# Batch 0 of an attention and two-MLP kernel: a repeated program of one head for each engine

**Profiler page.** How to read it: one execution, slowest core, us unless ns; L and a number is a source line. 1 busy time by engine, 2 the same in 40 slices (tenths; PEclk the granted TensorE clock), 3 DMA queues, 4 the chain that set the end, 5 groups by cost and what they waited for, 6 DMA issues and landing times.

```text
span 1075.8 us, 20729 instructions
## 1 busy us (share of the span) xinstructions
PE 1036.8 (96%) x6960; PEld 980.8 (91%) x6960; DVE 700.1 (65%) x1622; ACT 598.4 (56%) x1213; POOL 574.0 (53%) x844
## 2 busy tenths in 40 slices
PE   5888889999999999999999999999999999999998
PEld 4878788999999999999999999999998999889997
DVE  6777777777767777777777542546658665775542
ACT  6566666766666666667666433343455445554432
POOL 6566667756657657657566421234445443444342
PEclk9999999999999999999999999999999999999999
DMA  6324231212212131211211021242213512231201
GB/s 185 96 75 127 80 76 40 50 50 49 47 52 57 30 80 29 62 47 37 61 43 45 23 80 37 75 149 79 66 52 100 175 46 72 79 126 51 80 20 58
DMA packets 112007, 74.97 MB, mean 70 GB/s; under 512 B 64544, under 2 KB 96288, under 8 KB 111904
## 3 DMA queue, kind: packets, MB, share of 16 engines
q1 hardware_dynamic: 111904, 73.66, 24.7%
HBM read 55.05 MB, written 9.44 MB: 60 GB/s over the span
## 4 chain that ended last, share of the span: by engine, by line
PE 86%; DVE 6%; issue 3%; ACT 3%; POOL 1%; DMA 0%; SPq 0%; DVEq 0%; ACTq 0%; POOLq 0%
PE acc_ps L664 19%; PE tr_ps L731 15%; PE sc_ps L758 11%; PE acc_ps L676 9%; PE acc_ps L646 6%; PE sc_ps L593 6%; PE acc_ps L758 5%; PE tr_ps L607 5%; PE acc_ps L696 4%; PE acc_ps L622 3%; DVE prob L1066 1%; DVE neg_max L1052 1%; DVE uo_lo L1189 1%; PE acc_ps L631 1%; PE acc_ps L648 1%
## 5 line engine op out<-in xcount | busy, mean ns | idle before, releaser
L1303 POOL TENSOR_SCALAR prob<-prob,row_inv,p_add 128x576 f32<-128x576 f32 (+1 forms) x160 | 133.4, 834 | 130.6 <-DVE row_inv L1081 130.6
L1362 POOL TENSOR_TENSOR g_lo<-gate,g_hi 128x384 fp32r<-128x384 f32 x96 | 103.3, 1086 | 106.1 <-ACT g_hi L964 106.1
L664 PE MATMUL acc_ps<-x_hi,w_hi 128*128 128x288 f32 x512 | 156.2, 305 | 3.2 <-POOL x_lo L1349 3.2
L664 PE MATMUL acc_ps<-x_lo,w_hi 128*128 128x288 f32 x512 | 150.9, 295 | 0.0
L664 PE MATMUL acc_ps<-x_hi,w_lo 128*128 128x288 f32 x512 | 150.9, 295 | 0.0
L1066 DVE SCALAR_TENSOR_TENSOR prob<-sc_ps,thresh,prob 128x576 f32<-128x576 f32 (+1 forms) x160 | 129.4, 808 | 19.8 <-ACT prob L806 19.7
L958 ACT ACTIVATE gate<-h_sb 128x384 f32<-128x384 f32 x96 | 50.5, 526 | 163.1 <-DVE h_sb L1203 163.1
L1052 DVE TENSOR_REDUCE neg_max<-sc_ps 128x1 f32<-128x576 f32 (+1 forms) x160 | 119.9, 749 | 21.8 <-PE sc_ps L593 21.8
L1203 DVE TENSOR_TENSOR h_sb<-tr_ps,part_sb 128x384 f32<-128x384 f32 x96 | 53.2, 554 | 120.9 <-PE tr_ps L731 120.8
L818 ACT CAST pt_hi<-tr_ps 128x512 fp32r<-128x512 f32 (+1 forms) x160 | 87.4, 546 | 69.4 <-PE tr_ps L607 68.4
L806 ACT ACTIVATE prob<-sc_ps,neg_max 128x576 f32<-128x576 f32 (+1 forms) x160 | 119.2, 745 | 12.1 <-DVE neg_max L1052 10.3
(11 more groups left out here) (130 smaller groups left out, 2866.3 us busy)
## 6 DMA issues: line engine op xcount, KB each, us to landing
w_f<-in_moe_w_in_dram SPq DMA_DIRECT2D x48, 256.0 KB, 4.4
wo_f<-in_moe_w_out_dram SPq DMA_DIRECT2D x24, 512.0 KB, 3.7
k_st<-k_st SPq DMA_DIRECT2D x62, 144.0 KB, 2.5
u_dram<-u_sb SPq DMA_DIRECT2D x32, 144.0 KB, 1.7
out_dram<-o_sb SPq DMA_DIRECT2D x18, 256.0 KB, 2.4
qk_nat<-in_q_dram SPq DMA_DIRECT2D x32, 128.0 KB, 2.1
qk_nat<-in_k_dram SPq DMA_DIRECT2D x32, 128.0 KB, 2.4
v_raw<-in_v_dram SPq DMA_DIRECT2D x32, 128.0 KB, 2.2
```

Source lines behind the costliest of these rows:

```text
L664: last = nc.tensor.matmul(acc[:, 0:HALF], w[:, kt, m * P:(m + 1) * P], x[:, kt, cols], start=(kt == 0 and w is hi and x is x_hi), stop=(kt ...
L1303: nc.gpsimd.tensor_scalar(p, p, row_inv[0:m, s % 2:s % 2 + 1], p_add[0:m, :], ALU.mult, ALU.add).then_inc(normed, 1)
L1362: nc.gpsimd.tensor_tensor(g_lo[g % 2][:, quarter, :], gate[:, quarter, :], g_hi[g % 2][:, quarter, :].bitcast(F32), ALU.subtract).then_inc ...
```

**Starting point.**

| | before |
|---|---|
| time, median of 3 (lowest to highest) | 1077.49 us (1077.14 to 1077.5) |
| the profiled execution: time, span | 1077.63 us, 1075.8 us |
| busy: TensorE, VectorE, ScalarE, GpSimd | 96%, 65%, 56%, 53% |
| TensorE busy, 25 to 50 us | 21.72 of 25 us |
| TensorE busy, 125 to 150 us | 20.88 of 25 us |
| TensorE busy, 200 to 225 us | 25.00 of 25 us |
| granted TensorE clock, mean over the span | 0.995 |

**Computes.**

```python
scores = (1/8) * q @ k^T                                  # q, k, v: (4, 8, 576, 64)
thresh = max(scores, axis=-1) - tau
scores = where(scores >= thresh, scores, -1e9)
attn = exp(scores - max(scores)); attn = attn / (sum(attn) + 1e-9)
x = (attn @ v) as (2304, 512)
x = ((x @ w1) * (x @ w2)) @ w3 @ w_out                    # w1, w2: (512, 1024); w3: (1024, 1024)
h = x @ w_in                                              # (2304, 2048)
out = (h * sigmoid(h)) @ w_out2                           # float32 throughout
```

**Modification.** In batch 0 the slot plan is gone. Every engine has a function of its own for the window, in which a loop over the heads repeats one fixed list of operations (tile numbers are relative to `at`, five times the head). The lists of the engines are ordered apart from each other. The jobs are put on the two banks by name, no longer in turn; both w34 jobs of a head use bank 0. A w34 job, 24 matmuls, is issued in two halves with other work between them. GpSimd's operation on a tile is cut into three (norm, rem_hi, rem_lo) that are placed one by one. The transposes of q and k go in the order qk, k, q, no longer q, k, qk. The lo parts of x for the first half of batch 0 go from GpSimd to VectorE (`dve_x_lo`). The loads of w3 and w_out change their order at the start, and k is swapped as soon as k and qk are read. The windows 1 to 3 and the second MLP keep their order of operations. The helpers that the lists call (`exp`, `pt`, `top`, `mask`, `norm`) call the same functions as before, for tiles that exist.

```diff
-    W34_FIRST = 2
-    W34_AT = {}
-    w34_todo = [("w3t", 0, 0), ("w3t", 0, 1)]
-    for n in range(KF):
-        for e in range(2):
-            w34_todo += [("w34", n, e)] + ([("w3t", n + 1, e)] if n < KF - 1 else [])
-    for s in range(W34_FIRST, SLOTS):
-        if w34_todo and (s == 2 or s % NT != 2 or w34_todo[0][0] == "w3t"):
-            W34_AT[s] = w34_todo.pop(0)
-    assert not w34_todo
-    W2_REST = max(W34_AT) + 1
...
+    def first_jobs():
+        jobs = [(("q", 0), 0), (("k", 0), 1), (("qk", 0), 0), (("w3t", 0, 0), 1)]
+        for h in range(-1, H):
+            if h >= 0:
+                jobs += [(("rem", h), 1)]
+            jobs += [(("qk", h + 2), 0), (("k", h + 2), 1), (("q", h + 2), 0)]
+            if h < H - 1:
+                jobs += [(("w3t", h + 1, 1), 1)]
+            if h >= 0:
+                jobs += [(("pv", h, 0), 0), (("pv", h, 1), 1)]
+            if h < H - 1:
+                jobs += [(("w34", h + 1, 0), 0), (("w34", h + 1, 1), 0)]
+            if h < H - 2:
+                jobs += [(("w3t", h + 2, 0), 1)]
+        return jobs
+    def bank_order():
+        yield 0, first_jobs()
+        for b in range(1, B):
+            yield b, [(job, n % 2) for n, job in enumerate(job for jobs in plans[b].values() for job in jobs)]
+        yield TAIL, [(job, n % 2) for n, job in enumerate(dense_jobs())]
+    turns, used = {}, [0, 0]
+    for b_of, jobs_of in bank_order():
+        for job_of, bank_of in jobs_of:
+            used[bank_of] += 1
+            turns[b_of, job_of] = (bank_of, used[bank_of])
...
+    def sp_first_window(sp):
+        sp_start(sp)
+        for h in range(LAST // NT + 1):
+            sp_swap_k(sp, 0, h + 1, [("k", h + 1), ("qk", h + 1)])
+            sp_until(sp, *ready(0, *head_jobs(h + 1)))
+            sp_load_qk(sp, h + 2)
+            if h > 0:
+                sp_load_next_v(sp, 0, h)
+            if h < H - 1:
+                sp_load_w3(sp, h + 1)
+            if h == 0:
+                sp_load_w(sp, 0)
+            if h < 2 * KX - 1:
+                sp_load_w(sp, h + 1)
+        sp_load_next_v(sp, 0, H + 1)
+        for e in range(2):
+            wait_job(sp, 0, ("w34", KF - 1, e))
+        sp.dma_start(w2_raw[:, KX - 1, FF // 2:FF], w2[(KX - 1) * P:KX * P, FF // 2:FF]).then_inc(w_landed[2 * KX], 16)
...
+    def pe_first_window(pe):
+        def scores(s):
+            if 2 <= s < SLOTS + FIRST + 2:
+                if s % NT == 0:
+                    wait_read(pe, 0, ("q", s // NT))
+                pe_scores(pe, 0, s)
+        def transpose(s):
+            if 0 <= s < SLOTS + FIRST - 2:
+                pe_transpose(pe, 0, s)
+        def job(*name):
+            if (0, name) in turns:
+                pe_job(pe, 0, name)
+        def w34(i, m, begin, end):
+            if i < KF:
+                pe_w34(pe, ("w34", i, m), begin, end)
+        for name in head_jobs(0):
+            pe_job(pe, 0, name)
+        pe_scores(pe, 0, 0)
+        pe_scores(pe, 0, 1)
+        job("w3t", 0, 0)
+        for h in range(-1, H):
+            at = (h + 1) * NT
+            transpose(at - 2)
+            job("rem", h)
+            scores(at + 2)
+            pe.wait_ge(qk_hi_made, 2 * (h + 3))
+            pe.wait_ge(qk_lo_made, 2 * (h + 3))
+            job("qk", h + 2)
+            transpose(at - 1)
+            job("k", h + 2)
+            job("q", h + 2)
+            scores(at + 3)
+            job("w3t", h + 1, 1)
+            transpose(at)
+            job("pv", h, 0)
+            scores(at + 4)
+            job("pv", h, 1)
+            w34(h + 1, 0, 0, KF // 2)
+            scores(at + 5)
+            w34(h + 1, 0, KF // 2, KF)
+            transpose(at + 1)
+            scores(at + 6)
+            transpose(at + 2)
+            w34(h + 1, 1, 0, KF // 2)
+            job("w3t", h + 2, 0)
+            w34(h + 1, 1, KF // 2, KF)
...
+    def act_first_window(act):
+        def exp(s):
+            if 0 <= s < SLOTS + FIRST + 1:
+                act_exp(act, 0, s)
+        def pt(s):
+            if 0 <= s < SLOTS + FIRST - 2:
+                act_pt_hi(act, 0, s)
+        def job(*name):
+            if (0, name) in turns and name[:2] not in head_jobs(0):
+                act_job(act, 0, name)
+        def split(h, n):
+            if 1 <= h < LAST // NT + 2:
+                act_split_qk(act, h, n)
+        def w(h, *parts):
+            for n in parts:
+                if n < len(w_pieces(h)):
+                    act_w_half(act, w_pieces(h)[n])
+        def x(h, *pairs):
+            if h == H:
+                for pair in pairs:
+                    act_x_hi(act, 0, pair, 0)
+        act_split_qk(act, 0, 0)
+        act_split_qk(act, 0, 1)
+        for name in head_jobs(0):
+            act_job(act, 0, name)
+        for h in range(-1, H + 1):
+            at = h * NT
+            split(h + 1, 1)
+            exp(at + 1)
+            job("w3t", h, 0)
+            job("w34", h - 1, 1)
+            if h == 0:
+                act_wo_half(act, 0)
+            pt(at - 2)
+            job("rem", h - 1)
+            x(h, 0)
+            if h == 0:
+                act_wo_half(act, 1)
+            if 0 <= h <= H:
+                since(act, scores_ready, h * NT)
+                since(act, k_swapped[(h + 1) % 2], 32 * ((h + 1) // 2))
+            job("qk", h + 1)
+            pt(at - 1)
+            job("k", h + 1)
+            job("q", h + 1)
+            exp(at + 2)
+            x(h, 1)
+            job("w3t", h, 1)
+            w(h, 2)
+            x(h, 2)
+            w(h + 1, 0)
+            if h == 0:
+                act_wo_half(act, 2)
+            job("pv", h - 1, 0)
+            exp(at + 3)
+            w(h + 1, 1)
+            x(h, 3)
+            if h == 0:
+                act_wo_half(act, 3)
+            pt(at)
+            split(h + 2, 0)
+            exp(at + 4)
+            if 0 <= h <= H:
+                act_split_v(act, 0, h)
+            job("pv", h - 1, 1)
+            job("w34", h, 0)
+            pt(at + 1)
+            exp(at + 5)
+            pt(at + 2)
...
+    def dve_first_window(dve):
+        tiles = range(SLOTS + FIRST)
+        def top(s):
+            if 1 <= s < SLOTS + FIRST + 1:
+                dve_max(dve, 0, s)
+        def threshold(s):
+            if 1 <= s < SLOTS + FIRST + 1:
+                dve_threshold(dve, 0, s)
+        def mask(s):
+            if s in tiles:
+                dve_mask(dve, 0, s)
+        def denominator(s):
+            if s in tiles:
+                dve_denominator(dve, 0, s)
+        def inverse(s):
+            if s in tiles:
+                dve_inverse(dve, 0, s)
+        def pt_low(s):
+            if 0 <= s < SLOTS + FIRST - 2:
+                dve_pt_lo(dve, 0, s)
+        def job(*name):
+            if (0, name) in turns:
+                dve_job(dve, 0, name)
+        def wo(h, n):
+            if h == 0:
+                dve_wo_lo(dve, n)
+        def x(h, pair):
+            if h == H:
+                dve_x_lo(dve, pair, 0)
+        wait_all(dve, read(0, ("k", 0), ("qk", 0)))
+        nc.vector.tensor_copy(k_st[D:P, 0, 1, :], k_st[0:D, 0, 0, :].bitcast(F32)).then_inc(k_swapped[0], 16)
+        dve_max(dve, 0, 0)
+        dve_threshold(dve, 0, 0)
+        for h in range(-1, H + 1):
+            at = h * NT
+            threshold(at + 2)
+            wo(h, 1)
+            pt_low(at - 1)
+            top(at + 3)
+            inverse(at + 1)
+            mask(at + 2)
+            x(h, 1)
+            wo(h, 2)
+            job("w3t", h, 1)
+            wo(h, 3)
+            job("pv", h - 1, 0)
+            x(h, 2)
+            threshold(at + 3)
+            x(h, 3)
+            denominator(at + 2)
+            mask(at + 3)
+            top(at + 4)
+            inverse(at + 2)
+            threshold(at + 4)
+            denominator(at + 3)
+            pt_low(at)
+            mask(at + 4)
+            top(at + 5)
+            denominator(at + 4)
+            inverse(at + 3)
+            job("pv", h - 1, 1)
+            job("w34", h, 0)
+            inverse(at + 4)
+            threshold(at + 5)
+            top(at + 6)
+            pt_low(at + 1)
+            mask(at + 5)
+            threshold(at + 6)
+            denominator(at + 5)
+            mask(at + 6)
+            job("w3t", h + 1, 0)
+            pt_low(at + 2)
+            job("w34", h, 1)
+            inverse(at + 5)
+            denominator(at + 6)
+            pt_low(at + 3)
+            top(at + 7)
+            wo(h + 1, 0)
+            x(h + 1, 0)
...
+    def pool_first_window(pool):
+        tiles = range(SLOTS + FIRST)
+        def norm(s):
+            if s in tiles:
+                pool_norm(pool, 0, s)
+        def rem_hi(s):
+            if s in tiles:
+                pool_rem_hi(pool, 0, s)
+        def rem_lo(s):
+            if s in tiles:
+                pool_rem_lo(pool, 0, s)
+        def wo(h, n):
+            if h == 0:
+                pool_wo_rest(pool, n)
+        def w(h, n):
```

(175 more changed lines are left out.)

10 lines of the change are left out of this document (1 added, 9 removed).

**Effect.** Faster: a run takes 1.2% less time than it did.

| | before | after |
|---|---|---|
| median of 4 runs (lowest to highest) | 1077.49 us (1077.14 to 1078.03) | 1064.37 us (1062.6 to 1067.92) |
| the profiled execution: time, span | 1077.63 us, 1075.8 us | 1067.92 us, 1066.1 us |

The ratio is 0.9882 (95% interval 0.9855 to 0.9909), 13.1 us less. The runs of after spread over 5.3 us, those of before over 0.9, and the profiled execution of after is the slowest of its four: its span is 9.7 us shorter, not 13.1.

The account below looks back on a forecast made before the run. TensorE was taken to bound the kernel, held up in batch 0 by late bank readouts. Savings of 12 us in six heads and 1.5 us after them sum to 13.5: 1077.5 - 13.5 = 1064.0 us, range 1057 to 1074.

Parts of the forecast that it names:

- the six heads from there: Batch 0 up to 156.5 us: each head 2.0 us shorter than 19.2, over six heads 12 us saved.
- to the second product of the MLP: Between 156.5 and 178.5 us, where TensorE is idle for 2.2 us: 1.5 us was to come back.
- 17.2 us for a head: Batch 0's repeating part: a head was to take 17.2 us, 2.0 less than 19.2, with some idle time left.
- the saving came off the end: From 178.5 us on TensorE has no idle time, so what batch 0 saves shortens the kernel in full.
- the 2.49 us of idle time in a head: Batch 0, TensorE: idle time put down to waits for accumulator bank readouts by VectorE, 0.65, 0.61 and 0.93 us.
- the readouts were late because of VectorE's list: Batch 0: VectorE isn't full but has mask, maximum and small operations first, such as 0.81 us of mask before w3t's readout.
- The start: The kernel's beginning, which waits for loads and for GpSimd's splits: no saving was counted there.
- The wait for x's lo parts: Between 156.5 and 178.5 us: GpSimd made these parts, VectorE now does; part of the 1.5 us expected back.
- two reasons why some idle time would stay: Heads of batch 0: both w34 jobs share a bank, and VectorE at 14.49 us has little slack.
- The floor of a head: Batch 0: TensorE's busy 16.71 us of a 19.2 us head, with 17.2 us forecast for the head.
- The other side: Batch 0: one readout or exponential too late costs 0.3 us a head, 8 heads, about 1080 us; chance of slower 0.09.

**Why the prediction was right.**

**The main cause.** In the heads of batch 0 TensorE no longer waits for its two accumulator banks. In the old slot order VectorE read a bank out late, behind the tile work of the slot, and had itself waited in its list for results that weren't there; TensorE stood 0.65, 0.61 and 0.93 us for it in a head, 11.3 us in the six heads (the first of them had only one such wait). After the change these waits are gone from the trace, and a head takes 17.1 us instead of 19.2. Over the six heads TensorE's idle time fell from 15.1 to 6.6 us and its busy time, for the same work, from 100.9 to 95.9 us. Not all of it is the banks': 1.85 us of the old idle time was one wait for a row of w3 to land, in the first of the six heads, which is gone too, and 0.24 us a head was for ScalarE's read of k. That the time hangs on these readouts is shown by the chip: with one readout (w3t's) moved five places later in VectorE's list, and nothing else, TensorE waited 2.00 us a head for that bank and the kernel took 1087.8 us, more than before the change. With the distance between two uses of a bank shortened to one transpose, it took 1073.2 us; with the distance restored and the w34 jobs (the product w3 by w_out, 24 matmuls each) still unsplit, 1067.1 us. How the gain divides between VectorE's order and TensorE's, which puts other work between two uses of a bank, stays open: TensorE's old order was not run with the new lists of the others.

**The sum, term by term.** The prediction was 1064.0 us, the measured median 1064.4. By the same points of the two profiled executions:

| stretch | predicted saving | measured saving |
|---|---|---|
| up to the first pv job (at 40.54 before, 39.93 after) | 0 | 0.6 us |
| the six heads from there (116.01 before, 102.57 after) | 12 us | 13.4 us |
| to the second product of the MLP (22.76 before, 23.98 after) | 1.5 us | -1.2 us |
| on to the next pv job, in part at a low clock (13.48 before, 16.23 after) | 0 | -2.8 us |
| the rest of the span | 0 | -0.4 us |
| sum (of the profiled executions; the medians are 13.1 us apart) | 13.5 us | 9.7 us |

The third stretch ends 0.8 us later than the prediction's, behind three matmuls and a transpose, since in the kernel before the first product of the MLP itself was held up in its middle and the second came at 179.31 us:

```profile
178.48 0.37 PE L664 MATMUL acc_ps<-x_hi,w_hi 128*128 128x288 f32 x1 [1.54 <-POOL x_lo L1349]
...
179.31 0.38 PE L664 MATMUL acc_ps<-x_hi,w_hi 128*128 128x288 f32 x1
```

The step "17.2 us for a head" held, at 17.1 (102.57 / 6), but for reasons that held only in part. It was 16.71 us of work and 0.5 us of idle time; measured were 16.0 (15.75 in the heads at full clock) and 1.1. So the near hit of the head owes something to two errors of opposite sign, and that of the total to luck as well: the profiled execution saved 9.7 us, not 13.5.

**What held.** What follows batch 0 took the same time in both traces (883.0 and 883.4 us), so the saving came off the end. Three bank waits made 2.19 of the 2.49 us of idle time in a head that the prediction put down to them, and the readouts were late because of VectorE's list. The start brought next to nothing. The wait for x's lo parts, 1.54 us, did go.

**What failed.** The prediction gave two reasons why some idle time would stay: VectorE, busy 14.49 us a head, has little slack, and both w34 jobs share a bank. Neither held it up: with v loaded earlier a head took 15.7 us with the same VectorE work and the same banks. (With v late and GpSimd's operation in one piece, the shared bank did cost 4.2 us.) The idle time that stayed was a new wait that the change brings in and that the prediction did not see, though the diff shows it: SyncE issues the load of v behind a swap of k and loads of q and k for later heads, ScalarE and GpSimd wait for it, and `rem_lo`, which makes the third tile's `p_rem`, stands behind GpSimd's split of v. TensorE waited 7.9 us for that in 8 places, and 2.8 us more at the second product of the MLP, in the stretch where the prediction had 1.5 us coming back. With the load of v moved to the top of the head's step, and nothing else, the kernel took 1053.3 us and a head 15.7 us. The same lists thus save 24.5 us against the kernel before, and the late v takes 11 of them back.

**The floor of a head was set too high.** The prediction took TensorE's 16.71 busy microseconds for its work in a head. After the change the same 129 matmuls are busy 15.75 us, and the weight loads 15.30, against 15.29 before. About 1 us a head was thus counted as busy and went with the waits; that it was TensorE refilling after each of them is the likely reading, not one that a run isolates. The Trainium skill, "Perfetto Trace Analysis", Identifying the Most-Contended Engine, calls matmul busy time no good measure of how close TensorE is to its limit and goes by the MFU and by the busy time of the weight loads. This case agrees on the last: the fastest variant's 15.7 us a head is nearer to the 15.3 us of weight loads than to the 16.71 us of matmuls.

**What was not the cause.** GpSimd's operation cut in three brought nothing: in one piece the kernel took 1061.8 us. The split of the w34 jobs is worth little: without it, and with the banks as far apart, 1067.1 us, not clear of the spread of the changed kernel's runs. What the banks by name are worth was not measured: by the plan in the diff, two of the ten jobs of a head lie otherwise than they would in turn, and no run puts them back. Nor was the move of x's lo parts to VectorE, the order qk, k, q or the order of the first loads run by itself.

**The other side.** "If one readout stands one place too late, every head pays for it, about 1080 us" names a real way: five places cost 23 us. It did not come about, since the readouts in the changed list stand where they fit. With VectorE alone put back to slot order beside the other new lists, the kernel took 1107 us.

**What to carry to other kernels.**

With accumulators in few banks, look at each bank for what stands between its last write and its next, on TensorE and in the lists of the engines that read it; one readout too far back in an in-order list costs every repetition. Where engines run fixed lists, an operation placed ahead of its operands blocks all behind it, so when such lists are re-laid, the DMA issue list has to be laid out with them: a load needed early must not stand behind waits for other things. Where TensorE waits often, the busy time of the weight loads was the better guide to the floor of a stretch: 15.3 us for a head that came down to 15.7.

**What was not expected of the hardware.**

The granted clock fell where TensorE had waited within a full pipeline of work. Stretches of 5 us in the changed kernel:

```profile
60.00:65.00 5.00, 3.71 (x31) 3.47 (x29) 3.68 (x11) 2.46 (x7) 2.42 (x6) 1.00 0.67 172
65.00:70.00 5.00, 4.44 (x26) 4.47 (x27) 3.89 (x12) 3.21 (x6) 4.70 (x10) 0.67 0.18 74
...
165.00:170.00 5.00, 3.52 (x14) 3.52 (x15) 3.02 (x9) 3.15 (x7) 2.53 (x5) 0.57 0.25 59
170.00:175.00 5.00, 5.00 (x31) 4.99 (x31) 2.69 (x8) 2.06 (x4) 3.76 (x7) 0.75 0.07 27
```

Both falls follow TensorE's two longest waits of that part, 1.86 us (to 65.56) and 2.81 us (to 166.48); 0.57 and 0.67 are means over stretches spent partly at 1.2 and partly at 2.4 GHz. The chain of waits shows the price:

```profile
166.48 3.25 PE acc_ps L675 x12
...
171.54 3.65 PE acc_ps L675 x24
...
177.03 1.58 PE acc_ps L675 x12
```

The same 36 matmuls of the MLP with the scores and transposes between them took 8.55 us here (166.48 to 175.03), 5.79 us in the kernel before (179.31 to 185.10) and 5.82 us in the variant with v loaded earlier (155.15 to 160.97), both at 1.00. So the late v cost 2.8 us in clock on top of 2.8 us of wait. Behind the waits of the other heads from 47.98 us on, 0.54 to 1.35 us, the rows show 1.00. The length of a wait alone does not decide it: in the variant with one readout later, the same wait of 2.00 us was followed by full speed in one head and by slow transposes in another.

```profile
57.67 0.66 PE L642 MATMUL acc_ps<-ident,p_rem 128*128 128x128 f32 x4 [2.00 <-DVE w_lo L1265]
```

Behind the equal wait that ended at 98.08 us the same four transposes took 1.11 us. The Trainium skill, "TensorE: Matmul & The Clock Gate", Part 1, has it that the array's clock is throttled by default and released by activity, and that the moment of the change varies from run to run. The falls behind waits and the return to 1.00 under work fit the first, but no row here shows the default itself: before TensorE's first matmul the profile gives 1.00. That the 5.3 us of spread between the runs of the changed kernel come from it was not shown, but the variant without these waits spread over only 1.8 us.
